# Moving the split of x of chunk 2 (first 384 tokens) ahead of the powers and the inverse of the second 384 tokens

**Profile.** The page is one execution under the profiler, slowest core; times in us unless marked ns, Lnnn a source line. Parts: engine busy times, 40 slices in busy tenths (PEclk is TensorE's granted clock), DMA queues, the critical chain, the costliest instruction groups (busy, mean ns, idle before and its releaser), DMA issues.

```text
span 1118.6 us, 15456 instructions
## 1 busy us (share of the span) xinstructions
PE 1012.4 (91%) x5972; PEld 912.3 (82%) x5972; DVE 680.3 (61%) x1291; ACT 516.7 (46%) x831; POOL 41.5 (4%) x41
## 2 busy tenths in 40 slices
PE   0067599999999999999999999999999999999997
PEld 0066498999899998999999988888888888888886
DVE  5989989999899989994333653423324224233221
ACT  5524476585757566564445753323233223232211
POOL 0000000000000000000000116000000000000000
PEclk9998699999999999999999999999999999999999
DMA  4574562717555364544212522010010100000000
GB/s 170 151 214 135 169 192 80 238 44 216 145 151 174 116 189 122 149 126 125 88 43 71 163 92 72 1 57 1 1 57 0 42 14 0 29 1 1 29 1 30
DMA packets 78440, 103.38 MB, mean 92 GB/s; under 512 B 4898, under 2 KB 60962, under 8 KB 77474
## 3 DMA queue, kind: packets, MB, share of 16 engines
q1 hardware_dynamic: 70226, 81.81, 24.0%
q10 hardware_dynamic: 7136, 16.52, 4.4%
q0 software_dynamic: 1008, 4.13, 2.1%
HBM read 65.28 MB, written 33.03 MB: 88 GB/s over the span
## 4 chain that ended last, share of the span: by engine, by line
PE 58%; DVE 3%; ACT 2%; DMA 2%; issue 1%; POOL 0%; ACTq 0%; DVEq 0%
PE s_val L1481 13%; PE s_gate L1481 13%; PE s_acc L1462 13%; PE f_acc L454 7%; PE f_up L445 7%; PE f_turn L995 1%; DMA f_up_stage<-w_val 1%; DMA f_big<-aP 1%; PE f_turn L1026 1%; PE f_turn L1013 1%; PE f_turn L1009 1%; PE s_sum L1403 0%; DMA f_wrk<-f_wrk 0%; ACT f_ramp L680 0%; PE f_turn L979 0%
## 5 line engine op out<-in xcount | busy, mean ns | idle before, releaser
L1433 DVE TENSOR_TENSOR s_silu<-s_silu,s_val 128x512 f32<-128x512 f32 x72 | 49.4, 686 | 234.2 <-PE s_val L1481 234.2
L445 PE MATMUL f_up<-f_x_hi,f_wi_hi 128*128 128x384 f32 x384 | 131.5, 342 | 18.6 <-DVE f_x_lo L905 18.6
L454 PE MATMUL f_acc<-f_g_hi,f_wo_hi 128*128 128x384 f32 x384 | 135.6, 353 | 9.2 <-DVE f_g_lo L915 9.1
L445 PE MATMUL f_up<-f_x_hi,f_wi_lo 128*128 128x384 f32 x384 | 129.3, 337 | 0.0
L445 PE MATMUL f_up<-f_x_lo,f_wi_hi 128*128 128x384 f32 x384 | 129.2, 336 | 0.0
L454 PE MATMUL f_acc<-f_g_hi,f_wo_lo 128*128 128x384 f32 x384 | 129.1, 336 | 0.0
L454 PE MATMUL f_acc<-f_g_lo,f_wo_hi 128*128 128x384 f32 x384 | 128.9, 336 | 0.0
L680 ACT ACTIVATE f_ramp<-f_up,f_consts 128x384 f32<-128x384 f32 x128 | 73.6, 575 | 99.0 <-PE f_up L445 95.3
L1411 ACT ACTIVATE s_g_hi<-s_silu 128x512 fp32r<-128x512 f32 x72 | 45.5, 632 | 158.9 <-DVE s_silu L1433 158.9
L910 DVE SCALAR_TENSOR_TENSOR f_ramp<-f_ramp,f_up 128x384 f32<-128x384 f32 x128 | 70.0, 548 | 66.1 <-ACT f_ramp L683 66.0
L1409 ACT ACTIVATE s_silu<-s_gate 128x512 f32<-128x512 f32 x72 | 43.0, 597 | 131.5 <-PE s_gate L1481 131.4
(11 more groups left out here) (131 smaller groups left out, 2051.8 us busy)
## 6 DMA issues: line engine op xcount, KB each, us to landing
qd<-f_qpk SPq DMA_DIRECT2D x24, 384.0 KB, 3.3
kd<-f_kpk SPq DMA_DIRECT2D x24, 384.0 KB, 4.2
f_qT<-qd SPq DMA_DIRECT2D x23, 384.0 KB, 3.9
f_kT<-kd SPq DMA_DIRECT2D x23, 384.0 KB, 3.4
f_big<-aP ACTq DMA_DIRECT2D x6, 1152.0 KB, 8.8
f_kk<-kP SPq DMA_DIRECT2D x8, 576.0 KB, 6.1
f_qraw<-qP SPq DMA_DIRECT2D x24, 192.0 KB, 3.3
f_v<-vP SPq DMA_DIRECT2D x24, 192.0 KB, 4.8
```

What stands on the lines that cost most here:

```text
L445: last = nc.tensor.matmul(dst, w[:, i, k, :], xs[:, k, :], start=(k == 0 and w is wi[0] and xs is x[0]), stop=(k == KT - 1 and w is wi[1]))
L454: last = nc.tensor.matmul(acc[k][:, :], w[:, i, k * P:(k + 1) * P], g[:, t % LAG, :], start=(i == 0 and w is wo[0] and g is g_hi), stop=(i ...
L1433: nc.vector.tensor_tensor(silu[:, i % LAG, :], silu[:, i % LAG, :], ps_val[i % 2][:, :], ALU.mult)\
```

**Starting point.**

- median of 3 runs (lowest, highest): 1121.36 us (1120.89, 1123.05)
- the profiled execution: its time, its span: 1120.52 us, 1118.6 us
- busy in the span: TensorE, VectorE, ScalarE: 1012.4 us (91%), 680.3 us (61%), 516.7 us (46%)
- mean granted clock of TensorE: 0.987

**Task.**

```python
mag = np.sqrt(a_re * a_re + a_im * a_im)
scale = np.minimum(mag, 0.999) / (mag + 1e-06)      # a_re, a_im are scaled by this
for t in range(768):                                # 4 batches x 8 heads, D = 48
    S_re, S_im = ar * S_re - ai * S_im + k_t v_t^T, ar * S_im + ai * S_re
    y[t] = q_t @ S_re
x = y                                               # 3072 tokens x 384
h = x @ w_in                                        # 384 x 2048
g = 0 if h <= -1, (h + 1) ** 2 / 4 between, h if h >= 1
x = g @ w_out                                       # 2048 x 384
# second layer: RMS norm, silu(x @ w_gate) * (x @ w_val), @ w_out (width 1536)
```

**Patch.** In the list of VectorE `("xlo", 2, 0)` and two pieces of the split of the weights, `("w_lo", 8, 9, 0)` and `("w_lo", 9, 10, 0)`, stand ahead of `("power", 0, 3, 1)`. In the list of ScalarE `("xhi", 2, 0)` stands ahead of `("pow", 0, 2, 1)`. The lists of TensorE and of the DMA queue are the same.

```diff
--- before.py
+++ after.py
@@ -292,9 +292,9 @@
     ("block", 12, 1), ("block", 13, 1), ("state", 1, 0), ("block", 14, 1), ("block", 15, 1), ("totals", 1),
     ("level", 0, 1), ("xlo", 0, 0), ("level", 1, 1), ("level", 2, 1), ("mask", 2, 0, 0), ("level", 3, 1), ("mask",
     2, 1, 0), ("level", 4, 1), ("apply", 0, 1), ("q", 0, 1), ("apply", 1, 1), ("apply", 2, 1), ("q", 1, 1),
-    ("xlo", 1, 0), ("power", 0, 3, 1), ("state", 2, 0), ("scale", 0, 0, 3, 2), ("scale", 1, 0, 3, 2), ("invert",
-    0, 0, 3, 1), ("invert", 1, 0, 3, 1), ("q", 2, 1), ("kk", 0, 3, 1), ("k", 0, 1), ("xlo", 2, 0), ("scale", 2, 0,
-    3, 2), ("w_lo", 8, 9, 0), ("normalise", 0, 3, 2), ("w_lo", 9, 10, 0), ("k", 1, 1), ("w_lo", 10, 11, 0),
+    ("xlo", 1, 0), ("xlo", 2, 0), ("w_lo", 8, 9, 0), ("w_lo", 9, 10, 0), ("power", 0, 3, 1), ("state", 2, 0),
+    ("scale", 0, 0, 3, 2), ("scale", 1, 0, 3, 2), ("invert", 0, 0, 3, 1), ("invert", 1, 0, 3, 1), ("q", 2, 1),
+    ("kk", 0, 3, 1), ("k", 0, 1), ("scale", 2, 0, 3, 2), ("normalise", 0, 3, 2), ("k", 1, 1), ("w_lo", 10, 11, 0),
     ("block", 1, 2), "g", ("w_lo", 11, 12, 0), ("block", 2, 2), "lo", ("block", 3, 2), "g", ("block", 4, 2),
     ("w_lo", 12, 13, 0), ("mask", 0, 0, 1), ("mask", 0, 1, 1), ("block", 5, 2), ("k", 2, 1), ("w_lo", 13, 14, 0),
     "lo", "g", "g", ("w_lo", 14, 15, 0), ("block", 6, 2), ("state", 0, 1), ("block", 7, 2), "lo", ("w_lo", 15, 16,
@@ -372,7 +372,7 @@
     ("pow", 1, 2, 0), ("pow_inverse", 0, 1, 0), ("pow", 2, 3, 0), ("pow_inverse", 1, 2, 0), ("pow_inverse", 2, 3,
     0), ("kt", 0, 0), ("nim", 0, 3, 1), ("y", 0, 0), ("a_load", 2), ("kt", 1, 0), ("w_hi", 10, 11, 0), ("y", 1,
     0), ("squares", 0, 3, 2), ("xhi", 0, 0), ("kt", 2, 0), ("xhi", 1, 0), ("y", 2, 0), ("root", 0, 3, 2), ("set",
-    0), ("inverse", 0, 3, 2), ("pow", 0, 2, 1), ("pow", 2, 3, 1), ("pow_inverse", 0, 3, 1), ("xhi", 2, 0), "up",
+    0), ("inverse", 0, 3, 2), ("xhi", 2, 0), ("pow", 0, 2, 1), ("pow", 2, 3, 1), ("pow_inverse", 0, 3, 1), "up",
     "up", ("nim", 0, 3, 2), "up", ("w_hi", 11, 12, 0), "hi", ("kt", 0, 1), ("w_hi", 12, 13, 0), "hi", ("w_hi", 13,
     14, 0), "up", ("w_hi", 14, 15, 0), ("a_load", 3), ("y", 0, 1), "hi", "hi", ("w_hi", 15, 16, 0), "up", ("kt",
     1, 1), "hi", ("squares", 0, 3, 3), "up", "up", ("xhi", 0, 1), "hi", "hi", ("root", 0, 3, 3), ("set", 0), ("y",
```

**Forecast.** The prediction took TensorE, full from 134 us, as the bound, with its first product with w_out 5 us late behind the keys' transpose and the "g" chain: 1121.4 + 5.0 = 1126.4 us, range 1123.4 to 1128.4.

**After the run.**

| | before | after |
|---|---|---|
| median of 12 runs (lowest, highest) | 1121.19 us (1118.24, 1123.24) | 1124.94 us (1122.35, 1129.33) |
| the profiled execution: its time, its span | 1120.52, 1118.6 us | 1124.44, 1122.6 us |
| busy: TensorE, VectorE, ScalarE | 1012.4, 680.3, 516.7 us | 1013.2, 681.6, 516.9 us |

The account below looks back on a forecast made before the run.

Parts of the forecast that it names:

- TensorE's start on its products with w_in, 6.7 us earlier: TensorE's first product with w_in, waiting for the split of chunk 2, would start near 115.9 instead of 122.62.
- The powers, 6.7 us later: "power" on VectorE would move from 110.97 to about 117.7, behind the landing, ScalarE's squares and VectorE work.
- the landing of x of chunk 2: Load of chunk 2 into its single buffer: latest landing taken as 114.75, when ScalarE took it up.
- 1.9 us of split weights on VectorE: Two weight pieces on VectorE, counted as 2 x 0.95 us in the delay of "power".
- The stretch from "power" to the keys, 10.0 us, stays: From VectorE's "power" to its keys of the second half: 10.0 us unchanged, so keys at about 127.7.
- The transpose of the keys at about 136 instead of 129.3, 6.7 us later: TensorE's transpose of the second half's keys, behind three "up" blocks, would wait for late keys, ending the head start.
- The first product with w_out 5 us late: TensorE's first product with w_out needs both the "g" chain and the transpose; put 5 us late.
- the chain through the nonlinearity ("g") is only 4.3 us late: VectorE does split and weight pieces, 2.4 us, earlier, so scan and first "g" come only some 4.3 us late.
- TensorE is full from 134 us, so the delay stays: TensorE is busy 16.00 of 16.00 us from 134 on, so the 5 us delay is not made up.
- The way to a faster kernel, a head start of 6.7 us that passes through: Keys' path has slack or TensorE's 6.7 us head start passes through: about 1115 us; chance of faster 0.05.

**Why the prediction was right in direction and near in size.**

The prediction was 1126.4 us (1123.4 to 1128.4), and 1124.94 us was measured, 3.75 us over the kernel before where 5.0 were forecast. Below, what is early or late in a profile is counted against the kernel before from one mark, ScalarE's copy of y (the result of the attention) of chunk 2, which nothing that was moved precedes. "power" is VectorE's first step of the inverse that the keys of the second half of 384 tokens are scaled by, and it needs squares from ScalarE.

**The main cause.** The change puts a rounding of chunk 2 on ScalarE ahead of the squares for the inverse of the second half. Its data are not there yet: the load into the single buffer of x is issued only behind the split of chunk 1, so ScalarE stands idle for 4.91 us and VectorE for 3.19 us, the squares start only behind the rounding, and "power" and the keys of the second half come 5.42 us later. The transpose of these keys on TensorE comes 5.57 us later, and TensorE, full from there on, does not make it up. With ScalarE's rounding moved alone the keys were as late (5.47 us) and the kernel took 1127.37 us, ratio 1.0046 (1.0025 to 1.0066). With a second buffer for this chunk and its load issued ahead of one load of queries neither engine waited for the load, the keys were only 2.14 us late (VectorE's own work in front of "power") and the kernel took 1121.31 us, ratio 1.0000 (0.9986 to 1.0014). With the split early but behind the powers the keys were 0.47 us late and it took 1120.51 us, ratio 0.9987 (0.9969 to 1.0005).

The Trainium skill states on the page "PSUM — Partial Sum Buffer", section "Engine vs sequencer instructions", that the queues of ScalarE and VectorE are strictly first in, first out. The traces agree: both engines stood idle behind the item that waited for the load, 4.91 and 3.19 us, though the squares behind it on ScalarE needed nothing from it.

**TensorE's start on its products with w_in, 6.7 us earlier: right in kind.** It was 7.89 us earlier.

**The powers, 6.7 us later: right in mechanism, too large.** They were 5.42 us late. The term that was mis-sized is the landing of x of chunk 2. It was put at 114.75, where ScalarE took it up in the kernel before; but there ScalarE was busy until then, and this is only an upper bound, 3.8 us behind the issue of the load at 110.93. The trace of the kernel before has the landing itself, in the view of its DMAs (load, size, us from issue to landing):
```profile
f_xf<-yd SPq DMA_DIRECT2D x1, 192.0 KB, 2.7
```
That is 113.6, 1.1 us ahead of the bound. After the change ScalarE waited for the load, and it took 2.56 us from issue (108.01) to rounding (110.57). The prediction put 1.9 us of split weights on VectorE beside ScalarE's squares, and it was the squares that counted: with the pieces put back in their old places VectorE idled 1.81 us for the squares, "power" came as late, and the kernel took 1125.90 us, ratio 1.0045 (1.0027 to 1.0062).

On the same load, the Trainium skill's page "DMA: Bandwidth & Descriptors", section "Anatomy of one DMA — SWDGE (gpsimd) path", gives a fixed cost of about 2.0 us and the bytes at 436 GB/s. For this load of 192 KB that would be about 2.5 us, an estimate by that page, though this load goes through a hardware queue; the 2.56 us of the trace are close to it.

**The stretch from "power" to the keys, 10.0 us, stays: right.** It is 10.01 us before and after.

**The transpose of the keys at about 136 instead of 129.3, 6.7 us later: 1.1 us too much.** It comes 5.57 us later, the mis-sized landing again.

**The first product with w_out 5 us late, since the chain through the nonlinearity ("g") is only 4.3 us late: near in size, and for another reason.** It was 4.32 us late, and only the keys held it up. The last input from the other chain, g_lo, was done before it (133.70 against 135.34). About 1.6 us of the keys' delay went into slack: before, TensorE waited 2.35 us behind the transpose for ScalarE's copy of the keys, which stood behind other work. The clock of TensorE was lower there and took 0.3 us back. The first g was 3.2 us late, not 4.3. So the prediction took 1.7 us off the delay of the transpose for a chain that did not count, and slack that it had not seen took off 1.25: that the two are close is luck.

**TensorE is full from 134 us, so the delay stays: right.** The window from 134 to 150 us is 16.00 of 16.00 us busy in both kernels. The copy of y of chunk 3 is 4.81 us late and that of chunk 14 still 4.86 us; in a second profile of the same kernel they are 3.72 and 3.93 us late. From the mark to the end of the program the two profiles take 6.9 and 3.8 us longer than the kernel before, so one profile alone does not give the size of the loss; the twelve timed runs of each do.

**The way to a faster kernel, a head start of 6.7 us that passes through: it did not happen.** With the split early but behind the powers, so that the keys were hardly delayed, and the start on w_in was 6.05 us earlier, the copy of y of chunk 3 came 0.17 us earlier, and the time did not differ from the kernel before beyond its interval (0.9969 to 1.0005).

**What stays open.** How much of the loss is TensorE's clock behind its wait for the keys, and how much the late keys by themselves, was not separated by a timed run. From the transpose to the copy of y of chunk 3 it takes 11.27 us with the clock at 0.61 from 132 to 141 us, and 8.35 us at the full clock in a kernel in which 120 filling products of the identity kept TensorE busy through the wait. But the kernel before has the low level there as well (0.92 in the window from 134 to 150, against 0.84 after), so only the difference counts. An estimate of it from the rows: from the transpose to the product of queries and keys it takes 1.63 us in both profiles after and 1.23 us at the full clock, from there to the first product with w_out 1.70 us against 1.36 before, and from there to the copy of y of chunk 3 7.94 and 7.12 us against 7.45 before. Added up, the clock makes some 1.2 us of the 4.8 in the first profile and 0.4 us of the 3.7 in the second; the rest goes to the late keys. The kernel with the second buffer has one profile, of the longest of its twelve executions (1125.49 us); there the copy of y of chunk 3 is still 2.42 us late, so that its loss is gone rests on the median and its interval. The buffer and the earlier load were not tried apart. A filling of 56 products, meant to hold the clock, held it in part: it fell to 0.66 behind 1.04 us of idle, where it was 0.50 without the filling. The stretch from the transpose to the copy took 9.99 us, but the keys landed 1.0 us later, and the kernel took 1124.74 us, ratio 1.0041 (1.0024 to 1.0059).

**What to carry to other kernels.**

- On engines that work through their lists in order, an item must not be moved ahead of where its data land. Look up the issue and the landing of its load first: the view of the DMAs has the time between them (2.7 us here), while the start of a consumer that was busy until then is only an upper bound (3.8 us here).
- The largest idle in a profile is not what its repair is worth. Here 8 of 18 us of it were removed, and 13.7 us of idle stood in front of the next item instead: the 7.9 us of the head start and the 5.6 us by which that item's own data came later.
- Before moving an item ahead, follow what it pushes back. Here that was the head of the only chain that the bottleneck engine still had to wait for.

**What the runs showed of the hardware that was not expected.**

- At the same place (80 to 90 us, where the change has moved nothing), the granted clock was 0.69 and 0.63 in the profile of the kernel before, 1.00 and 1.00 in the first profile after and 0.75 and 0.57 in the second profile of that same kernel. This goes with some 4 us in the step from the copy of y of chunk 0 to that of chunk 1 (14.99, 11.22 and 15.27 us), as much as the whole effect of the change.
- TensorE was busy with filling products for 12.67 us and idle for 1.04 us, and its clock still fell to 0.66 in the 5 us behind, where it waited 0.40 us more for ScalarE's copy of the keys. Without the filling, behind 13.74 us of idle, it was 0.50 there. With 26.96 us of filling and no idle in front of the transpose it stayed at 1.00 through the same work (length of the window, PE, PEld, DVE, ACT and POOL busy, granted clock, DMA share, GB/s):
```profile
148.00:156.00 8.00, 7.60 (x74) 7.01 (x72) 6.21 (x12) 4.77 (x9) 0.00 (x0) 1.00 0.46 131
```
